# Visiting every batch's heads twice, and spreading the first layer's half products evenly over the slots

**Profiler page.** How to read it: one execution, slowest core, us unless ns; L and a number is a source line. 1 busy time by engine, 2 the same in 40 slices (tenths; PEclk the granted TensorE clock), 3 DMA queues, 4 the chain that set the end, 5 groups by cost and what they waited for, 6 DMA issues and landing times.

```text
span 1139.8 us, 21020 instructions
## 1 busy us (share of the span) xinstructions
PE 1103.7 (97%) x7472; PEld 1037.7 (91%) x7472; DVE 766.0 (67%) x1977; ACT 643.9 (56%) x1230; POOL 587.4 (52%) x657
## 2 busy tenths in 40 slices
PE   5989899999999999999999999999999999999998
PEld 4777899999999999999999999988999999999997
DVE  5777677677677677776731014688787877878775
ACT  5777665656566565656543325555555555555554
POOL 5887887675866677676644446422222222222222
PEclk9999999999999999999999999999999999999999
DMA  5453322122222212121010203320101001010000
GB/s 145 128 157 104 105 63 70 51 62 74 58 54 59 61 49 79 44 70 52 21 51 10 93 2 125 116 84 1 56 1 56 1 1 56 1 56 1 29 1 28
DMA packets 72969, 64.81 MB, mean 57 GB/s; under 512 B 26016, under 2 KB 58272, under 8 KB 72864
## 3 DMA queue, kind: packets, MB, share of 16 engines
q1 hardware_dynamic: 67952, 58.45, 17.9%
q10 hardware_dynamic: 4912, 5.01, 1.3%
HBM read 49.28 MB, written 13.63 MB: 55 GB/s over the span
## 4 chain that ended last, share of the span: by engine, by line
PE 83%; DVE 7%; ACT 4%; issue 2%; DMA 2%; POOL 1%; SPq 0%; POOLq 0%; ACTq 0%; DVEq 0%
PE acc L131 8%; PE acc L132 8%; PE acc L133 8%; PE hidden L131 7%; PE hidden L133 6%; PE hidden L132 6%; PE pT L949 6%; PE outs L978 3%; PE outs L979 3%; PE scores L133 3%; PE scores L131 3%; PE scores L132 3%; PE pT L131 3%; PE pT L133 3%; PE pT L132 3%; PE scores L938 3%
## 5 line engine op out<-in xcount | busy, mean ns | idle before, releaser
L541 POOL TENSOR_TENSOR g_lo<-g,g_hi 128x384 fp32r<-128x384 f32 x96 | 97.7, 1017 | 305.9 <-ACT g_hi L572 305.9
L515 POOL TENSOR_SCALAR probs<-probs,inv_sum,flat 128x576 f32<-128x576 f32 x144 | 120.6, 839 | 126.6 <-DVE inv_sum L795 126.1
L131 PE MATMUL hidden<-x_hi,w_hi 128*128 128x256 f32 x576 | 170.9, 297 | 2.9 <-DVE x_lo L820 1.6
L131 PE MATMUL acc<-g_hi,w_hi 128*128 128x256 f32 x576 | 163.9, 285 | 0.2 <-POOL g_lo L536 0.2
L132 PE MATMUL acc<-g_lo,w_hi 128*128 128x256 f32 x576 | 162.9, 283 | 0.0
L133 PE MATMUL acc<-g_hi,w_lo 128*128 128x256 f32 x576 | 162.7, 283 | 0.0
L133 PE MATMUL hidden<-x_hi,w_lo 128*128 128x256 f32 x576 | 162.6, 282 | 0.0
L132 PE MATMUL hidden<-x_lo,w_hi 128*128 128x256 f32 x576 | 162.4, 282 | 0.0
L759 DVE TENSOR_SCALAR_CACHE_REDUCE s_neg<-scores 128x576 f32<-128x576 f32 x126 | 95.0, 754 | 70.1 <-PE scores L939 70.1
L531 POOL TENSOR_TENSOR rg<-rg 128x256 f32<-128x256 f32 x144 | 102.7, 713 | 75.7 <-ACT rg L646 74.8
L572 ACT ACTIVATE pt_hi<-pT 128x640 fp32r<-128x640 f32 x108 | 76.2, 705 | 69.0 <-PE pT L949 65.3
(11 more groups left out here) (116 smaller groups left out, 3082.0 us busy)
## 6 DMA issues: line engine op xcount, KB each, us to landing
k_raw<-kT SPq DMA_DIRECT2D x64, 144.0 KB, 2.9
q_raw<-qT SPq DMA_DIRECT2D x62, 144.0 KB, 3.0
y<-w_in SPq DMA_DIRECT2D x26, 256.0 KB, 2.7
y<-w_out SPq DMA_DIRECT2D x26, 256.0 KB, 3.0
x<-y ACTq DMA_DIRECT2D x9, 512.0 KB, 2.9
x_raw<-x SPq DMA_DIRECT2D x6, 768.0 KB, 5.0
out<-y SPq DMA_DIRECT2D x18, 256.0 KB, 2.4
v_raw<-v SPq DMA_DIRECT2D x32, 128.0 KB, 2.6
```

What stands on the lines that cost most here:

```text
L131: pe.matmul(out, a_hi, b_hi, start=first, stop=False, **flags)
L515: pool.tensor_scalar(probs[:, t, :], probs[:, t, :], inv_sum[:, t:t + 1], flat[:, t:t + 1], ALU.mult, ALU.add).then_inc(probs_ready, 1)
L541: pool.tensor_tensor(g2_lo[:, k % GRING, :], g2[:, k % 2, :], g2_hi[:, k % GRING, :].bitcast(F32), ALU.subtract).then_inc(g2_split, 1)
```

**Starting point.**

- time, median of 3 runs (lowest to highest): 1140.54 us (1139.99 to 1141.46)
- the profiled execution: time, span: 1141.58 us, 1139.8 us
- TensorE (PE) busy: 1103.7 us, 97%
- VectorE (DVE) busy: 766.0 us, 67%
- ScalarE (ACT) busy: 643.9 us, 56%
- GpSimd (POOL) busy: 587.4 us, 52%
- moved by DMA: 64.81 MB

**Task.**

```python
# q, k, v: (4, 8, 576, 64); w_in: (512, 2048), w_out: (2048, 512), for either layer
scores = 0.125 * np.matmul(q, k.transpose(0, 1, 3, 2))
thresh = np.max(scores, axis=-1, keepdims=True) - tau
scores = np.where(scores >= thresh, scores, -1000000000.0)
scores = scores - np.max(scores, axis=-1, keepdims=True)
attn = np.exp(scores)
attn = attn / (np.sum(attn, axis=-1, keepdims=True) + 1e-09)
x = np.matmul(attn, v)             # to (2304, 512): tokens x model
h = x @ w_in                       # first layer
x = np.maximum(h, 0.0) ** 2 @ w_out
h = x @ w2_in                      # second layer
sp = np.where(h > 20.0, h, np.log1p(np.exp(np.minimum(h, 20.0))))
out = (h * np.tanh(sp)) @ w2_out
```

**Patch.** The heads of a batch are visited twice, first for queries 0 to 255 (four tiles a pair, none shared), then for queries 256 to 575 (five tiles, one shared). There are 144 tiles and 64 weighings of a head's queries as before. Keys and values are loaded, copied and split in each of the 64 visits, before in each of the 32 heads; raw keys and queries have two buffers in place of one. The low part of the queries is taken on VectorE, before on GpSimd. The first layer's first block needs only the first 16 tiles; its steps begin in slot 25, and the unsplit stretch ends after 16 tiles, before after 36. A step is cut in four units (half a product each), of which a slot takes four, or three where it also weighs (to slot 150). Weights of the first layer are prepared every 2.5 slots, before every 3.

```diff
...
-PAIRS = BATCH * HEADS // 2
-PER = 9
-TILES = PAIRS * PER
-MIXED = 4
+TB1 = 256
+FIRST = TB1
+REST = SEQ - FIRST
+PAIRS = HEADS // 2
+ROUNDS = BATCH * 2 * PAIRS
+VISITS = 2 * ROUNDS
+def part_of(k):
+    return k // PAIRS % 2
+def tiles_in(k):
+    return 4 + part_of(k)
+START = [sum(tiles_in(e) for e in range(k)) for k in range(ROUNDS)]
+TILES = START[-1] + tiles_in(ROUNDS - 1)
+PLACE = [(k, j) for k in range(ROUNDS) for j in range(tiles_in(k))]
+MIXED = 2
+def head_of(v):
+    k = v // 2
+    return k // (2 * PAIRS) * HEADS + k % PAIRS * 2 + v % 2
 LAG = 3
-WHOLE_TILES = HEADS // 2 * PER
-WHOLE_CHUNKS = HEADS * 2
-CHUNK_AT = [(1, 0, 256), (MIXED, 0, 320), (6, 64, 320), (8, 0, 256)]
-COLUMN = [0, 128, 0, 128, 256, 64, 192, 0, 128]
-TB1 = 256
+WHOLE_TILES = 4 * PAIRS
+WHOLE_CHUNKS = 2 * PAIRS
+CHUNK_AT = [[(1, 0, FIRST), (3, 0, FIRST)], [(MIXED, 0, REST), (4, HD, REST)]]
+COLUMN = [[0, 128, 0, 128], [0, 128, 256, 64, 192]]
 NB1 = TOK // TB1
 STEPS = NB1 * FT
 GRING1 = 3
 LAG2 = 2
-Y_ONLY = 12
-BEGIN = [40, 58, 76, 94, 112, 130, 147, 163, 179]
-BESIDE = 6
-STEP_AT = {BEGIN[b] + f + (f // 8 if b < BESIDE else 0): (b, f) for b in range(NB1) for f in range(FT)}
+Y_ONLY = 8
+FIRST_SLOT, ALONE = 25, 150
 def chunk_ended(n):
     if 0 <= n < TILES:
-        for c in range(4):
-            if CHUNK_AT[c][0] == n % PER:
-                return 4 * (n // PER) + c
+        k, j = PLACE[n]
+        for u in range(2):
+            if CHUNK_AT[part_of(k)][u][0] == j:
+                return 2 * k + u
     return None
+def chunk_at(c):
+    last, at, w = CHUNK_AT[part_of(c // 2)][c % 2]
+    return START[c // 2] + last, at, w
 def weighing_at(s):
     return w[0] if w is not None and w[1][-1] == QT - 1 else None
+def units_in(s):
+    if s < FIRST_SLOT:
+        return 0
+    if FIRST_SLOT < s < ALONE and (weighing_at(s) is not None or s in (FIRST_SLOT + 2, ALONE - 1)):
+        return 3
+    return 4
+UNIT_AT = [0]
+while UNIT_AT[-1] < 4 * (STEPS + LAG2):
+    UNIT_AT.append(UNIT_AT[-1] + units_in(len(UNIT_AT) - 1))
+SLOT_OF = [s for s in range(len(UNIT_AT) - 1) for _ in range(units_in(s))]
+BEGIN = [SLOT_OF[4 * FT * b] for b in range(NB1)]
+BEGIN2 = BEGIN[-1] + FT - EARLY2
+SLOTS = BEGIN2 + NB * FT + LEAD + 1
+def units_at(s):
+    return range(UNIT_AT[s], UNIT_AT[s + 1]) if s + 1 < len(UNIT_AT) else range(0)
 def step_at(s):
-    if s in STEP_AT:
-        b, f = STEP_AT[s]
-        return FT * b + f
+    for u in units_at(s):
+        if u % 4 == 1 and u // 4 < STEPS:
+            return u // 4
     return None
+def place_in_slot(s):
+    return 4 * step_at(s) + 1 - UNIT_AT[s]
...
     last = (b + 1) * TB1 - 1
-    pair = last // SEQ * DT + t
-    return 4 * pair + (3 if last % SEQ < 256 else 4)
...
+    k = (2 * (last // SEQ) + (0 if last % SEQ < FIRST else 1)) * PAIRS + t
+    return 2 * k + 2
...
-        def query_columns(h):
-            return slice(0, SEQ) if h % 2 == 0 else slice(HD, SEQ + HD)
-        KEYS_AT = {PER * (h // 2) + (0 if h % 2 else -4): h for h in range(1, BATCH * HEADS)}
-        QUERIES_AT = {s + 1: h for s, h in KEYS_AT.items()}
-        VALUES_AT = {PER * (h // 2) + (5 if h % 2 else 1): h for h in range(HEADS, BATCH * HEADS)}
-        LOAD_VALUES_AT = {PER * (h // 2 - 1) + (12 if h % 2 else 8): h for h in range(2, HEADS + 2)}
-        LOAD_VALUES_AT.update({s: h + 2 for s, h in VALUES_AT.items() if h + 2 < BATCH * HEADS})
-        WEIGHTS_AT = {3 * f + 1 + (1 if f >= Y_ONLY else 0): f for f in range(FT)}
+        def query_columns(v):
+            if part_of(v // 2) == 0:
+                return slice(0, FIRST) if v % 2 == 0 else slice(2 * HD, 2 * HD + FIRST)
+            return slice(0, REST) if v % 2 == 0 else slice(HD, HD + REST)
+        def queries_of(v):
+            return FIRST if part_of(v // 2) == 0 else REST
+        KEYS_AT = {START[v // 2] - (1 if v % 2 else 3): v for v in range(2, VISITS)}
+        QUERIES_AT = {s + 1: v for s, v in KEYS_AT.items()}
+        VALUES_AT = {START[v // 2] + (4 if v % 2 else 2) + (v < WHOLE_CHUNKS + 2): v
+                     for v in range(WHOLE_CHUNKS, VISITS)}
+        LOAD_VALUES_AT = {START[v // 2] + (2 if v % 2 else 1): v for v in range(2, WHOLE_CHUNKS + 2)}
+        LOAD_VALUES_AT.update({s: v + 2 for s, v in VALUES_AT.items() if v + 2 < VISITS})
+        WEIGHTS_AT = {5 * f // 2 + 3: f for f in range(FT)}
         SECOND_AT = {BEGIN[-1] + f + 3: f for f in range(FT)}
...
-        READ_AT = {BEGIN[b + 1] + (0 if b + 1 < BESIDE else 1): b for b in range(NB1 - 1)}
-        READ_AT[BEGIN[-1] + FT + LAG2 - 1] = NB1 - 1
+        READ_AT = {SLOT_OF[4 * (FT * (b + 1) - 1 + LAG2) + 3]: b for b in range(NB1)}
...
-            def load_qk(h):
-                if h > 0:
-                    sp.wait_ge(k_ready, h)
-                    sp.wait_ge(q_ready, h)
+            def load_qk(v):
+                u, h, w = v % 2, head_of(v), queries_of(v)
+                at = part_of(v // 2) * FIRST
+                if v >= 2:
+                    sp.wait_ge(k_ready, v - 1)
+                    sp.wait_ge(q_ready, v - 1)
                 for half in range(2):
                     rows = slice(half * HD, (half + 1) * HD)
-                    sp.dma_start(k_raw[rows, :], kT[h * HD:(h + 1) * HD, :]).then_inc(k_loaded, 16)
-                    if h > 0:
-                        sp.dma_start(q_raw[rows, :], qT[h * HD:(h + 1) * HD, :]).then_inc(q_loaded, 16)
...
+                    sp.dma_start(k_raw[rows, u, :], kT[h * HD:(h + 1) * HD, :]).then_inc(k_loaded[u], 16)
+                    if v > 0:
+                        sp.dma_start(q_raw[rows, u, 0:w], qT[h * HD:(h + 1) * HD, at:at + w]
+                                     ).then_inc(q_loaded[u], 16)
             load_qk(0)
             sp.dma_start(tau1[:, :], tau[0:1, 0:1].to_broadcast([P, 1])).then_inc(tau_loaded, 16)
+            load_qk(1)
             load_v(0)
+            load_qk(2)
+            load_v(1)
+            load_qk(3)
             load_weights(0)
-            load_qk(1)
             load_weights(1)
-            load_v(1)
             done = 0
...
-            def split_keys(h):
-                pool.wait_ge(k_high, h + 1)
-                pool.tensor_tensor(k_lo[:, h % 2, :], k_raw[:, :], k_hi[:, h % 2, :].bitcast(F32),
+            def split_keys(v):
+                pool.wait_ge(k_high, v + 1)
+                pool.tensor_tensor(k_lo[:, v % 2, :], k_raw[:, v % 2, :], k_hi[:, v % 2, :].bitcast(F32),
                                    ALU.subtract).then_inc(k_ready, 1)
-            def split_queries(h, s):
-                pool.wait_ge(probs_ready, s)
-                pool.wait_ge(q_high, h + 1)
-                q = q_split[HD:P, h % 2, query_columns(h)]
-                pool.tensor_tensor(q, q_raw[HD:P, :], q.bitcast(F32), ALU.subtract).then_inc(q_ready, 1)
-                pool.wait_ge(q_ready, h + 1)
...
+            pool.wait_ge(k_ready, 1)
+            split_keys(1)
             for s in range(SLOTS):
                 if 0 <= s - 1 < TILES:
                     normalise(s - 1)
                 if s in KEYS_AT:
                     split_keys(KEYS_AT[s])
-                if s in QUERIES_AT:
-                    split_queries(QUERIES_AT[s], s)
                 if s in VALUES_AT:
                     split_values(VALUES_AT[s])
...
-            def high_keys(h):
-                act.wait_ge(k_loaded, 32 * (h + 1))
-                if h >= 2:
-                    act.wait_ge(scores_ready, PER * (h // 2) - (0 if h % 2 else MIXED))
-                copy(k_hi[:, h % 2, :], k_raw[:, :]).then_inc(k_high, 1)
-            def high_queries(h):
-                act.wait_ge(q_loaded, 32 * (h + 1))
-                copy(q_split[:, h % 2, query_columns(h)], q_raw[:, :]).then_inc(q_high, 1)
+            def high_keys(v):
+                act.wait_ge(k_loaded[v % 2], 32 * (v // 2 + 1))
+                if v >= 2:
+                    act.wait_ge(scores_ready, START[v // 2] if v % 2 else
+                                START[v // 2 - 1] + 2 + part_of(v // 2 - 1))
+                copy(k_hi[:, v % 2, :], k_raw[:, v % 2, :]).then_inc(k_high, 1)
+            def high_queries(v):
+                act.wait_ge(q_loaded[v % 2], 32 * (v // 2 + 1))
+                copy(q_split[:, v % 2, query_columns(v)], q_raw[:, v % 2, 0:queries_of(v)]).then_inc(q_high, 1)
...
             high_keys(0)
             act.wait_ge(q_clear, 2)
             high_queries(0)
+            high_keys(1)
+            high_queries(1)
             for s in range(SLOTS):
                     whole_probs(s - LAG)
                 if WHOLE_TILES <= s - LAG < TILES:
                     high_probs(s - LAG)
+                i = step_at(s)
+                if i is not None and place_in_slot(s) == 0:
+                    rectify(i)
                 if s < TILES:
                     exponential(s)
+                if i is not None and place_in_slot(s) == 1:
+                    rectify(i)
                 if c is not None and c < WHOLE_CHUNKS:
```

(169 more changed lines are left out.)

54 lines of the change are left out of this document (18 added, 36 removed).

**Estimate beforehand.** TensorE was taken to bound the kernel from about 130 us on, the engines' hand-overs before that. Fifteen tiles at 1.2 us save 18 us, less 6 us taken back: about 12 us net, 1128 us, 8 times in 10 between 1117 and 1138.

**Outcome.** The edit cost 0.56% of the run time.

The changed kernel takes 1147.97 us (median of 4 runs, 1146.37 to 1149.25) against 1140.58 us: 1.0056 times the time before, 95% interval 1.0042 to 1.0070. It is slower by 7.4 us. The profiled execution took 1146.37 us, its span is 1144.3 us (before 1141.58 and 1139.8). DMA moved 79.00 MB in place of 64.81 MB.

The account below looks back on a forecast made before the run.

Parts of the forecast that it names:

- Where TensorE sets the pace: From about 130 us on, not before: a step costs 2.94 us of TensorE, a tile beside the layer 1.72 us.
- the rest: Other TensorE work, taken as nearly the same: scores, transposes, both layers; eight weighings, five whole matmuls to ten split, as even.
- The step that failed: Attention-only slots before the layer: added key preparation and the second visit's loads at the start take back 6 of 18 us.
- the early start: Layer's first step moves from slot 40 to 25; fifteen tiles save 1.2 us each, 18 us off the path.
- The price of a tile alone in the kernel before: First 120 us, attention alone: 38 tiles normalised, about 2.9 us a tile after a start of some 10 us.
- The price beside the layer: A tile beside the first layer adds 1.72 us to a full TensorE, about 1.2 us cheaper than a tile alone.
- GpSimd in slots 25 to 40: Weights, values, squares and keys meet on GpSimd there, put at 4.3 us of a slot of some 4.4.
- GpSimd's 2.6 us a slot: Attention-only slots: GpSimd's work rises from 2.3 to 2.6 us a slot, with keys copied and split twice as often.
- The other side: Strongest way to a slower kernel: GpSimd and ScalarE stretch the slots, 21 us in all; slower had chance 0.08.
- The way to 1143 us: 25 slots alone stretched by 0.5 us each, the next fifteen by 0.6 us, 21 us in all: about 1143 us.

**Why the prediction was wrong.**

The forecast was 1128 us, a gain of 12 us; the change costs 7.4 us.

- **Where TensorE sets the pace.** That it does so once the layer runs beside attention, and that a tile there costs 1.72 us and a step of the layer 2.94 us, held from 200 us on: 1.75 and 2.92 us after the change. Leaving the rest out of the sum was right too: from 200 to 600 us the two kernels start the same number of matmuls within 8.
- **The step that failed: that slots 0 to 24 keep their pace, but for 6 us taken back in all.** Tile 24 comes at 96.8 us in place of 78.8 us, 18.0 us late, and TensorE starts 350 matmuls in the first 100 us in place of 442. That is the main cause of the measured outcome. It is more than the early start brought.
- **What the early start is worth.** Fifteen tiles were to leave the stretch before the layer and save 1.2 us each, 18 us. The sign was right: with the first step put back to slot 40 alone, the changed kernel takes 1188.36 us, 40.4 us more; the tiles that run alone there take 4.3 us each, which is why its own gain is larger. The price of a tile alone in the kernel before was right as well: from tile 24 to tile 39 it took (122.7 - 78.8)/15 = 2.9 us. The price beside the layer was not, at first. From tile 24 to tile 40 the changed kernel took 78.0 us, with 339 of the layer's matmuls started in between, 14.1 steps of 24; with 2.94 us a step taken off, a tile cost 2.3 us and not 1.72. By tile 40, layer work taken off, the changed kernel was still 8.3 us behind, so that 9.7 of the 18.0 us were back; 3.8 us more came by the end of attention, which leaves the 4.5 us between the spans of the two profiled executions.
- **GpSimd in slots 25 to 40.** It was put at 4.3 us of a slot of 4.4 us. The sixteen slots took 4.9 us each, and GpSimd was busy for 75.40 of the 78 us, TensorE for 73.40; 60% of the chain of waits from 97 to 131 us lies on GpSimd's operations. They were longer than priced: a half weight split had a mean of 1.44 us there, against 1.28 us in the kernel before. Work added to GpSimd is paid here: with the low part of the queries moved back to it, tile 24 came 1.3 us sooner, but tile 40 came 2.2 us later and the kernel took 2.95 us more. So this term was too small, by about half a microsecond a slot.
- **Why slots 0 to 24 lose their pace.** A pair's keys and queries were prepared for nine tiles, and are now for four or five. The sum counted GpSimd's 2.6 us a slot against 2.9 us, engine by engine. But ahead of the layer the tiles go round a ring of exponential, mask, normalisation and transposes, and each engine takes its preparation in program order in between; in the chain of waits key, weight and query copies on ScalarE and the low part of the queries on VectorE stand ahead of the next mask. VectorE waited 9.7 us for query copies, and GpSimd 22.1 us for VectorE. With the keys of every second round cut to 16 columns alone the time stayed (1148.09 us). With keys and queries of every second round and nine weight slices' low parts cut together it fell by 10.6 us to 1137.34 us, with tile 16 at 60.4 us and tile 24 at 88.5 us. So preparation on several engines at once is shown to set part of the pace: 8.3 of the 18.0 us are back at tile 24. That run also leaves out work which the kernel before does in full, so it does not show what the added preparation alone costs.
- **The unsplit stretch was left out of the sum.** The change ends it after 16 tiles in place of 36. The first 16 tiles, unsplit in both kernels, lose 6.4 us, which split mode cannot explain. The next eight take (96.8 - 64.7)/8 = 4.0 us each against 2.6 us before, 11.6 us in all. In the kernel before, ending the unsplit stretch at 18 tiles costs 25.5 us, 1.4 us a tile, which for eight tiles would be 11 us. Yet the changed kernel gains nothing from 21 unsplit tiles (1147.58 us), and 1.5 us once the preparation is light. How the 9.7 us that the light preparation does not give back at tile 24 divide between split mode, the waits that remain and the value splits is open.
- **The other side.** The way to 1143 us that was named, 25 slots stretched by 0.5 us each and the next fifteen by 0.6 us, is what happened, with 18.0/24 = 0.75 us a slot and then about 0.5 us; it had a chance of 8%.
- **The granted clock** fell from 2.4 to 1.2 GHz in parts of 60 to 100 us (means 0.83 and 0.76), where TensorE was busy for 14 of 20 us. With added transposes it stood at 0.93 and 0.98 and the kernel took 1148.23 us. The Trainium skill (TensorE: Matmul & The Clock Gate, "What's actually happening") has the two levels follow how busy TensorE has been. The traces agree in direction: the kernel before, where TensorE was busy for 17.54 of the 20 us from 60 to 80 us, kept 2.4 GHz. But a mean over 20 us does not tell when it falls, for from 40 to 60 us the changed kernel kept 2.4 GHz with 14.54 us busy.

**What to carry to other kernels.**

When work is moved forward, price the stretch that it leaves behind: with the ring of hand-overs as it will be, and not by each engine's busy share. Work that is done more often to save a wait must be placed on the program order of every engine of the ring; look in the chain of waits for what stands ahead of the next link. Where cutting one suspect moves nothing, cut several at once before acquitting them, and cut them to the level of the kernel before and not below it, so that the result is the price of what was added.

**What the runs showed of the hardware.**

VectorE's operations on two operands in SBUF took longer beside some of GpSimd's in these traces: in the kernel after the split mask has a median of 819 ns and takes up to 1984 ns, and a query split takes between 421 and 1565 ns. Some of them, with GpSimd's beside them, by the timeline:

```profile
75.02 0.81 DVE L834 TENSOR_TENSOR pt_lo<-pT,pt_hi 128x640 fp32r<-128x640 f32 x1
...
76.00 1.40 POOL L533 TENSOR_TENSOR k_lo<-k_raw,k_hi 128x576 fp32r<-128x576 f32 x1
...
76.42 1.60 DVE L816 SCALAR_TENSOR_TENSOR probs<-s_neg,rows,probs 128x576 f32<-128x576 f32 x1
77.36 1.79 POOL L549 TENSOR_TENSOR w_lo<-rg,w_hi 128x512 fp32r<-128x512 f32 x1
...
79.11 1.28 POOL L552 TENSOR_TENSOR w_lo<-rg,w_hi 128x512 fp32r<-128x512 f32 x1
79.17 1.56 DVE L840 TENSOR_TENSOR q_split<-q_raw,q_split 64x320 fp32r<-64x320 f32 x1
```

The mask took 1.60 us beside GpSimd's key split; the weight split that met it took 1.79 us in place of 1.28. Over the whole of that kernel the 41 split masks that no operation of GpSimd overlaps take 798 to 820 ns each. The operation that reads pT, in PSUM, took 0.81 us beside a normalisation and at most 0.83 us anywhere in that kernel, and the unsplit mask, which reads the scores in PSUM, has a median of 817 to 818 ns in either kernel and never took more than 820 ns. So the split mask is not only a mask: it collides with the preparation, and where 18 more tiles ran split it took 1296 ns. The Trainium skill (GPSIMD Engine Reference, "1. Specifications") says that GpSimd shares its SBUF interfaces with VectorE and contends with instructions that have two SBUF inputs; the traces agree, by the masks above.
